# All matrix products as 64-row tiles, two side by side on different PSUM banks, pair by pair

**Profiler page.** The page is one execution under the profiler, slowest core; times in us unless marked ns, Lnnn a source line. Parts: engine busy times, 40 slices in busy tenths (PEclk is TensorE's granted clock), DMA queues, the critical chain, the costliest instruction groups (busy, mean ns, idle before and its releaser), DMA issues.

```text
span 2327.8 us, 27283 instructions
## 1 busy us (share of the span) xinstructions
PE 2295.3 (99%) x10240; PEld 1799.4 (77%) x10240; DVE 1601.6 (69%) x1789; ACT 1483.2 (64%) x1686; POOL 1318.8 (57%) x588
## 2 busy tenths in 40 slices
PE   6999999999999999999999999999999999999998
PEld 4777777777777777777777777777777777777776
DVE  8877777777777777888655556556556565565565
ACT  5777777777777777877855555545555555455553
POOL 3465565555555655556565555555655655556555
PEclk9999999999999999999999999999999999999999
DMA  4101011011010111211111111111111111111100
GB/s 92 33 17 33 19 32 33 17 33 33 17 34 23 28 33 26 52 41 29 55 37 38 31 34 28 42 35 28 35 38 30 35 28 41 35 28 37 39 14 14
DMA packets 245860, 77.21 MB, mean 33 GB/s; under 512 B 219872, under 2 KB 224224, under 8 KB 245728
## 3 DMA queue, kind: packets, MB, share of 16 engines
q1 hardware_dynamic: 244064, 75.27, 13.7%
q10 hardware_dynamic: 1664, 0.21, 0.1%
HBM read 46.07 MB, written 29.36 MB: 32 GB/s over the span
## 4 chain that ended last, share of the span: by engine, by line
PE 96%; DVE 2%; SPq 1%; issue 1%; ACT 0%; POOL 0%; DMA 0%; ACTq 0%; DVEq 0%; POOLq 0%
PE acc_a L268 29%; PE acc_b L274 19%; PE slot L218 11%; PE slot L219 10%; PE slot L223 10%; PE slot L221 10%; PE slot L233 7%; DVE mixed L527 1%; SPq L843 1%; DVE work L576 0%; DVE work L570 0%; SPq L852 0%; POOL g_lo L757 0%; DVE out_a_lo L564 0%; DMA x_raw<-in_x 0%
## 5 line engine op out<-in xcount | busy, mean ns | idle before, releaser
L757 POOL TENSOR_TENSOR g_lo<-work,g_hi 128x1024 fp32r<-128x1024 f32 x512 | 1237.9, 2432 | 997.0 <-DVE g_hi L587 479.7
L405 ACT ACTIVATE work<-slot 128x1024 f32<-128x1024 f32 x256 | 261.9, 1023 | 458.4 <-PE slot L233 429.6
L581 DVE SCALAR_TENSOR_TENSOR work<-work,slot 128x1024 f32<-128x1024 f32 x256 | 311.8, 1218 | 309.8 <-ACT work L407 308.8
L218 PE MATMUL slot<-xa_hi,in_a_hi 128*128 128x512 f32 x1024 | 422.4, 413 | 24.9 <-DVE in_a_lo L564 15.5
L570 DVE SCALAR_TENSOR_TENSOR work<-work,slot 128x1024 f32<-128x1024 int32 x256 | 309.3, 1219 | 196.0 <-ACT work L388 195.8
L219 PE MATMUL slot<-xa_hi,in_a_lo 128*128 128x512 f32 x1024 | 401.4, 392 | 0.0
L223 PE MATMUL slot<-xb,in_b_hi 128*128 128x512 f32 x1024 | 400.4, 391 | 0.0
L221 PE MATMUL slot<-xa_lo,in_a_hi 128*128 128x512 f32 x1024 | 400.0, 391 | 0.0
L388 ACT ACTIVATE work<-slot 128x1024 int32<-128x1024 f32 x256 | 260.0, 1020 | 175.1 <-PE slot L233 95.3
L587 DVE CAST g_hi<-work 128x1024 fp32r<-128x1024 f32 x256 | 264.3, 1043 | 152.6 <-PE acc_b L274 149.4
L576 DVE TENSOR_TENSOR work<-work,slot 128x1024 f32<-128x1024 f32 x256 | 309.0, 1218 | 45.4 <-ACT work L394 45.3
(11 more groups left out here) (74 smaller groups left out, 2400.8 us busy)
## 6 DMA issues: line engine op xcount, KB each, us to landing
x_raw<-mid SPq DMA_DIRECT2D x64, 256.0 KB, 2.9
mid<-y_a SPq DMA_DIRECT2D x32, 256.0 KB, 2.0
mid<-y_b SPq DMA_DIRECT2D x32, 256.0 KB, 2.4
x_t<-mid SPq DMA_DIRECT2D x64, 128.0 KB, 3.5
out<-out_t SPq DMA_DIRECT2D x128, 64.0 KB, 1.9
x_raw<-in_x SPq DMA_DIRECT2D x112, 68.0 KB, 2.5
x_raw<-in_x SPq DMA_DIRECT2D x118, 36.0 KB, 2.1
out<-out_t SPq DMA_DIRECT2D x128, 32.0 KB, 1.7
```

What stands on the lines that cost most here:

```text
L218: mm = pe.matmul(dst, lhsT=layer.in_a_hi[:, f], rhs=xa_hi[:, b, :], start=start, stop=False)
L581: dve.scalar_tensor_tensor(buf, buf, 1.0, slots[n % SLOTS][:], ALU.subtract, ALU.max).then_inc(g_ready, 1)
L757: pool.tensor_tensor(g_lo[:, n % G_BUFS, :], work[:, n % RING, :], g_hi[:, n % G_BUFS, :].bitcast(F32), ALU.subtract).then_inc(g_lo_ready, 1)
```

**Old kernel.**

| what | before |
|---|---|
| median of 3 runs | 2329.65 us |
| profiled execution, its own time | 2329.49 us |
| its span | 2327.8 us |
| PE busy | 2295.3 us (99%), 10240 matmuls |
| PEld busy (weight loads) | 1799.4 us (77%), 10240 loads |
| DVE busy | 1601.6 us (69%) |
| ACT busy | 1483.2 us (64%) |
| POOL busy | 1318.8 us (57%) |
| PE's share of the chain that ended last | 96% |
| mean granted TensorE clock | 0.998 |

**Computes.**

```python
w = softmax(weight, axis=-1)                      # 8 heads x 7 taps
out = np.einsum('hk,bskhg->bshg', w, x_unf)       # x_unf: x padded by 6, windows of 7 tokens
x = out.reshape(B * S, D)                         # 16384 x 192

def _moe_ref(x, w_in, w_out):                     # layer 1
    h = x @ w_in                                  # 192 -> 2048
    g = h * np.cos(h)
    return g @ w_out                              # 2048 -> 192

def _moe2_ref(x, w_in, w_out):                    # layer 2
    h = x @ w_in
    g = np.where(h > 0.0, h, np.exp(np.minimum(h, 0.0)) - 1.0)
    return g @ w_out
```

**Modification.** Every product of 128 rows is split into one of the lower 64 rows (`LOWER`) and one of the upper 64 (`UPPER`), each a tile of the array with its own weights. The program orders lower and upper tiles in turn, and two that stand beside each other write different banks: the two halves of a slot, or a half of a slot and an accumulator, or `acc_a` and `acc_b`. Both parts of a product go to the same bank, so a semaphore orders the lower tiles of a bank against the upper ones. One step makes the first product of pair n + 4 and the second of pair n; there are three kinds of steps, for the first pair of a tile (`opening_step`), the last (`closing_step`) and the others (`middle_step`). The last four second products of the program stay as they were, and so do the first products of the first four pairs. The loops of the other engines go pair by pair in place of the groups, and the mixing of the input on DVE is spread over the steps. The 14 mixes and the loads of a tile are the same instructions as before. GpSimd's waits for DVE's steps are laid out anew (`behind_step_of_dve`, not shown), and its `g_lo` stays one instruction a pair.

```diff
@@ -22,7 +22,7 @@
 G_BUFS = 3
 RING = 5
 SLOTS = 3
-GROUPS = ((0, 1, 2), (3, 4, 5), (6, 7))
+LEAD = 4
 
...
-        def first_products(pe, tile, pairs):
-            n = tile * PAIRS + pairs[0]
-            others = [tile * PAIRS + r for r in pairs[1:]]
-            wait_slot(pe, n)
-            if pairs[0] == 0:
-                l, t = tile // TILES, tile % TILES
+        LOWER, UPPER = slice(0, DB), slice(DB, P)
+
+        def slot_part(pe, n, rows, half, term, start=False, stop=False):
+            layer, r, b = layers[n // PAIRS1], n % PAIRS, n // PAIRS % 2
+            f = slice((2 * r + half) * P, (2 * r + half + 1) * P)
+            weights = (layer.in_a_hi, layer.in_a_lo, layer.in_a_hi, layer.in_b_hi, layer.in_b_lo)[term]
+            src = (xa_hi, xa_hi, xa_lo, xb, xb if rows is LOWER else xb_hi2)[term]
+            return pe.matmul(slots[n % SLOTS][:, half * TOK:(half + 1) * TOK], lhsT=weights[rows, f],
+                             rhs=src[rows, b, :], start=start, stop=stop)
+
+        def acc_a_part(pe, n, rows, unit, start=False, stop=False):
+            layer, k, b = layers[n // PAIRS1], n % PAIRS * 2 + unit % 2, n % G_BUFS
+            m = slice(unit % 2 * TOK, (unit % 2 + 1) * TOK)
+            weights = (layer.out_a_hi, layer.out_a_lo, layer.out_a_hi)[unit // 2]
+            src = (g_hi, g_hi, g_lo)[unit // 2]
+            return pe.matmul(acc_a[:], lhsT=weights[rows, k, :], rhs=src[rows, b, m], start=start, stop=stop)
+
+        def acc_b_part(pe, n, rows, unit, start=False, stop=False):
+            layer, k, b = layers[n // PAIRS1], n % PAIRS * 2 + unit % 2, n % G_BUFS
+            m = slice(unit % 2 * TOK, (unit % 2 + 1) * TOK)
+            src = (g_hi, g_lo)[unit // 2]
+            return pe.matmul(acc_b[:], lhsT=layer.out_b[rows, k, :, :].rearrange("p a d -> p (a d)"),
+                             rhs=src[rows, b, m], start=start, stop=stop)
+
+        def wait_first(pe, p):
+            wait_slot(pe, p)
+            if p % PAIRS == 0:
+                l, t = p // PAIRS1, p % PAIRS1 // PAIRS
                 pe.wait_ge(x_hi[l], 2 * (t + 1))
                 pe.wait_ge(xa_lo_ready[l], t + 1)
                 pe.wait_ge(xb_lo_ready[l], t + 1)
-            full_rows(pe, n, ("hi", "lo", "b"), start=True)
-            wait_slot(pe, others[-1])
-            half_rows(pe, n, stop=True).then_inc(h_ready, 1)
-            for m in others:
-                half_rows(pe, m, start=True)
-            for m in others:
-                full_rows(pe, m, ("hi", "lo", "b"), stop=True).then_inc(h_ready, 1)
+
+        def bursts(n):
+            return (PAIRS - 1) * (n // PAIRS) + n % PAIRS + 1
+
+        def middle_step(pe, n):
+            p = n + LEAD
+            wait_first(pe, p)
+            for i in range(4):
+                slot_part(pe, p, LOWER, 0, i, start=(i == 0))
+                slot_part(pe, p, UPPER, 1, i, start=(i == 0))
+            slot_part(pe, p, LOWER, 0, 4).then_inc(half0_lower, 1)
+            slot_part(pe, p, UPPER, 1, 4).then_inc(half1_upper, 1)
+            wait_g_hi(pe, n)
+            pe.wait_ge(g_free, n)
+            acc_a_part(pe, n, LOWER, 0)
+            pe.wait_ge(b_lower, n)
+            acc_b_part(pe, n, UPPER, 0)
+            acc_a_part(pe, n, LOWER, 1)
+            acc_b_part(pe, n, UPPER, 1)
+            pe.wait_ge(g_lo_ready, n + 1)
+            acc_a_part(pe, n, LOWER, 2)
+            acc_b_part(pe, n, UPPER, 2)
+            acc_a_part(pe, n, LOWER, 3)
+            acc_b_part(pe, n, UPPER, 3).then_inc(b_upper, 1)
+            acc_a_part(pe, n, LOWER, 4)
+            pe.wait_ge(half0_lower, n + 1)
+            slot_part(pe, p, UPPER, 0, 0)
+            acc_a_part(pe, n, LOWER, 5).then_inc(a_lower, 1)
+            slot_part(pe, p, UPPER, 0, 1)
+            pe.wait_ge(half1_upper, n + 1)
+            slot_part(pe, p, LOWER, 1, 0)
+            slot_part(pe, p, UPPER, 0, 2)
+            slot_part(pe, p, LOWER, 1, 1)
+            slot_part(pe, p, UPPER, 0, 3, stop=True)
+            slot_part(pe, p, LOWER, 1, 2)
+            pe.wait_ge(a_lower, bursts(n))
+            acc_a_part(pe, n, UPPER, 0)
+            slot_part(pe, p, LOWER, 1, 3, stop=True).then_inc(h_ready, 1)
+            acc_a_part(pe, n, UPPER, 1)
+            pe.wait_ge(b_upper, bursts(n))
+            for i in range(3):
+                acc_b_part(pe, n, LOWER, i)
+                acc_a_part(pe, n, UPPER, 2 + i)
+            acc_b_part(pe, n, LOWER, 3).then_inc(b_lower, 1)
+            acc_a_part(pe, n, UPPER, 5).then_inc(g_free, 1)
+
+        def opening_step(pe, n):
+            p, done = n + LEAD, n // PAIRS
+            wait_first(pe, p)
+            for i in range(2):
+                slot_part(pe, p, LOWER, 0, i, start=(i == 0))
+                slot_part(pe, p, UPPER, 1, i, start=(i == 0))
+            slot_part(pe, p, LOWER, 0, 2).then_inc(half0_lower, 1)
+            slot_part(pe, p, UPPER, 1, 2)
+            wait_g_hi(pe, n)
+            if 0 < done <= TILES:
+                pe.wait_ge(y_a_ready, done)
+            elif done > TILES:
+                pe.wait_ge(out_ready, 2 * (done - TILES) - 1)
+            acc_a_part(pe, n, LOWER, 0, start=True)
+            slot_part(pe, p, UPPER, 1, 3)
+            acc_a_part(pe, n, LOWER, 1)
+            slot_part(pe, p, UPPER, 1, 4).then_inc(half1_upper, 1)
+            acc_a_part(pe, n, LOWER, 2)
+            pe.wait_ge(half0_lower, n + 1)
+            slot_part(pe, p, UPPER, 0, 0)
+            acc_a_part(pe, n, LOWER, 3)
+            slot_part(pe, p, UPPER, 0, 1)
+            pe.wait_ge(g_lo_ready, n + 1)
+            acc_a_part(pe, n, LOWER, 4)
+            slot_part(pe, p, UPPER, 0, 2)
+            acc_a_part(pe, n, LOWER, 5).then_inc(a_lower, 1)
+            slot_part(pe, p, UPPER, 0, 3).then_inc(half0_upper, 1)
+            if 0 < done <= TILES:
+                pe.wait_ge(y_b_ready, done)
+            elif done > TILES:
+                pe.wait_ge(y_b2_ready, done - TILES)
+            pe.wait_ge(half1_upper, n + 1)
+            for i in range(3):
+                slot_part(pe, p, LOWER, 1, i)
+                acc_b_part(pe, n, UPPER, i, start=(i == 0))
+            slot_part(pe, p, LOWER, 1, 3, stop=True)
+            acc_b_part(pe, n, UPPER, 3).then_inc(b_upper, 1)
+            pe.wait_ge(half0_upper, done + 1)
+            slot_part(pe, p, LOWER, 0, 3)
+            pe.wait_ge(a_lower, bursts(n))
+            acc_a_part(pe, n, UPPER, 0)
+            slot_part(pe, p, LOWER, 0, 4, stop=True).then_inc(h_ready, 1)
+            acc_a_part(pe, n, UPPER, 1)
+            pe.wait_ge(b_upper, bursts(n))
+            for i in range(3):
+                acc_b_part(pe, n, LOWER, i)
+                acc_a_part(pe, n, UPPER, 2 + i)
+            acc_b_part(pe, n, LOWER, 3).then_inc(b_lower, 1)
+            acc_a_part(pe, n, UPPER, 5).then_inc(g_free, 1)
+
+        def closing_step(pe, n):
+            p = n + LEAD
+            wait_g_hi(pe, n)
+            for i in range(2):
+                acc_b_part(pe, n, LOWER, i)
+                acc_a_part(pe, n, UPPER, i)
+            pe.wait_ge(g_lo_ready, n + 1)
+            acc_b_part(pe, n, LOWER, 2)
+            acc_a_part(pe, n, UPPER, 2)
+            acc_b_part(pe, n, LOWER, 3).then_inc(b_lower, 1)
+            acc_a_part(pe, n, UPPER, 3)
+            wait_first(pe, p)
+            slot_part(pe, p, LOWER, 0, 0, start=True)
+            acc_a_part(pe, n, UPPER, 4)
+            slot_part(pe, p, LOWER, 0, 1)
+            acc_a_part(pe, n, UPPER, 5).then_inc(a_upper, 1)
+            for i in range(2):
+                slot_part(pe, p, LOWER, 0, 2 + i)
+                slot_part(pe, p, UPPER, 1, i, start=(i == 0))
+            slot_part(pe, p, LOWER, 0, 4).then_inc(half0_lower, 1)
+            slot_part(pe, p, UPPER, 1, 2)
+            pe.wait_ge(a_upper, n // PAIRS + 1)
+            acc_a_part(pe, n, LOWER, 0)
+            slot_part(pe, p, UPPER, 1, 3)
+            acc_a_part(pe, n, LOWER, 1)
+            slot_part(pe, p, UPPER, 1, 4).then_inc(half1_upper, 1)
+            pe.wait_ge(b_lower, n + 1)
+            for i in range(3):
+                acc_a_part(pe, n, LOWER, 2 + i)
+                acc_b_part(pe, n, UPPER, i)
+            acc_a_part(pe, n, LOWER, 5, stop=True)
+            acc_b_part(pe, n, UPPER, 3, stop=True).then_inc(g_free, 1)
+            pe.wait_ge(half0_lower, n + 1)
+            pe.wait_ge(half1_upper, n + 1)
+            for i in range(3):
+                slot_part(pe, p, LOWER, 1, i)
+                slot_part(pe, p, UPPER, 0, i)
+            slot_part(pe, p, LOWER, 1, 3, stop=True)
+            slot_part(pe, p, UPPER, 0, 3, stop=True).then_inc(h_ready, 1)
 
...
-            for n in (1, 2, 3):
+            for n in range(1, LEAD):
                 one_pair(pe, n)
-            pe.wait_ge(w_lo, IN_B_FAR + 1)
-            first_products(pe, 0, (4, 5))
-            pe.wait_ge(w_lo, OUT_B + 1)
-            for n in (0, 1, 2):
-                second_product(pe, n)
-            first_products(pe, 0, (6, 7))
```

(214 more changed lines are left out.)

**Estimate beforehand.** TensorE was taken to bound the kernel: the span of 2327.8 us less about 79 for changes of tiling gives 2249, plus about 15 for hand-overs, forecast as 2265 us, 8 times in 10 between 2243 and 2315.

**Outcome.** The edit saved 3.0% of the run time.

The changed kernel took 2260.23 us (2259.68 to 2262.23, 4 runs) against 2329.82 us before, a ratio of 0.9703 with a 95% interval of 0.9691 to 0.9715: 69.6 us less. The forecast was 2265 us, within 2243 to 2315.

The account below looks back on a forecast made before the run.

Parts of the forecast that it names:

- this term: Changes of tiling, three in each of 64 tiles: 0.41 to 0.42 us each goes away, about 79 us gained.
- Two half tiles side by side: TensorE's passes: 38 half tiles a pair run two together, so again 19 passes, at 0.227 us each.
- The step that failed: Banks passing between row groups: waits of 0 to 0.1 us at some ten hand-overs per tile, about 15 us lost.
- VectorE's work to fit: VectorE, busy 78% of layer 1 and 60% of layer 2 before: its work, spread over 4.3 us steps, fits.
- The strongest way to the other side: About ten tight hand-overs per tile each drain the array, 0.15 us: 96 us lost, kernel 2345 us; slower given 0.12.

**Why the forecast was right, and where a step of it failed.**

**The main cause: the array no longer changes between passes of 128 rows and tiles of 64.** Outside the start TensorE was the limit in both kernels, with 19 passes a pair at 0.2267 us. Before, each of three groups per tile of 512 tokens switched to 64-row tiles and back, and that cost 0.43 to 0.44 us beyond its passes. When the old order was kept and only the 64-row tiles were made passes of 128 rows, the kernel took 2360.7 us, against 2330.0 before: a whole pass a pair more (116 us) for only 30.6, so 85.5 us went with 195 changes, 0.44 each. When the new order was kept and the old mixture of sizes put into it, so that the array changed eight times a tile in place of three, it took 2466.9 us, against 2364.2 with passes of 128 rows alone: 0.43 us for each of 512. The forecast had read 0.41 to 0.42 from two places of the chain of waits, and 79 us from them; by 191 changes removed (195 less the four that stay at the start) at 0.44 it was 84. The mechanism of this term was right, and its size 5 us too small.

**The rest of the new order brings no gain.** With passes of 128 rows in both, the new order took 2364.2 us and the old 2360.7. The forecast had given it none; that it costs some us in the start was not in the forecast.

**Two half tiles side by side stay as good as one full pass.** The forecast took this from three successive passes of half tiles; it holds for 508 steps. Middle steps take 4.305 us, 19 x 0.2266. For row tiles the Trainium skill, in "TensorE: Matmul & The Clock Gate", Part 3, "The mechanism", states starts about 4 ns apart; the trace agrees within what it shows, 0 to 0.01 us apart in the middle steps.

**The step that failed: about 15 us for the hand-overs.** The forecast allowed 0 to 0.1 us at some ten hand-overs of a bank between the row groups. It set 0.45 to 0.49 us of room (three passes, 0.68, less 0.19 to 0.23 for the weight load behind the wait) against 0.49 needed, and took the 0.49 from ScalarE, which started 0.10 us after the modelled end of the tile that it waited for. The room was about right and the need too large: in the changed kernel the weight load behind such a wait starts 0.46 us after the start of the awaited tile, and with the hand-over moved closer it started 0.44 after it. So the hand-overs as the kernel has them lose nothing that could be measured: a tile of layer 1 takes 34.45 us, which is its 152 passes. The margin is small, 0.02 us before a load is late.

**What was lost instead, and luck.** About as much as the forecast allowed was indeed lost, but in two places that it put at nothing. First, a tile of layer 2 took 0.34 us above its passes, some 10 us in all. This was VectorE's transposition of `acc_a`, which stood behind a 0.73 us cast; the forecast expected VectorE's work to fit, by its busy share. With the two exchanged, the kernel took 2250.8 us in place of 2260.8, and a tile of layer 2 34.45 us. Second, the start lost some 5 us. TensorE waited 7.7 us for the input of the second tile in place of 2.8 (all its waits together 29.0 in place of 26.0), and the 5.0 us of work behind that wait ran at a granted clock of 0.50, 1.2 GHz, where the kernel before had 1.00; that costs about 2.5. No run took that wait by itself, so these 5 us are read from the traces and not shown by an experiment. The sum is 84 - 10 - 5 = 69 us, and 69.6 was measured (67.3 between the spans of the two profiled executions, the changed kernel's being the slowest of its four). That the total came near the forecast is partly luck: 5 us too few gained, and the 15 lost for other reasons than the one given.

**Why a late hand-over costs so little.** With one hand-over moved so close that only two passes (0.45 us) stand in between, a weight load behind the wait came 0.15 us late, but its tile started on time, 0.07 us behind the load in place of the usual 0.22, while the load takes 0.18. The Trainium skill says as much in "TensorE: Matmul & The Clock Gate", "Architectural detail: the array is 16× 32×32, not 1× 128×128": a matmul can begin before its weight load is complete; the trace agrees, with 0.07 us.

**The strongest way to the other side did not come.** It had been that each of ten hand-overs per tile drains the array for 0.15 us, 96 us in all. Even with the hand-over of `acc_a` one pass closer, six times a tile, the kernel took 2270.0 us, 9.8 more, not the 88 to 115 that the full weight load behind each wait would have cost. The late row group falls behind the other step by step, up to a whole pass, and from then on has its room. In layer 1 a tile took 0.12 us more, and 0.10 of it was lost at one place a tile, not at six.

**What to carry to other kernels.**

A change of tile size in the array has a price of its own, 0.43 us here, that no busy share shows: look for pieces of the chain of waits that are longer than their passes. Either gather such tiles, make them full passes if they are few, or split all the work evenly; what decides is changes x 0.43 against passes added x 0.227. When TensorE runs without gaps, look at what empties an accumulator at the end of a tile, and put it ahead of all work that only becomes ready at the same moment. And count a long wait of TensorE at more than its length: look at the granted clock of the work behind it. Here a wait of 2.8 us left the clock at 1.00, and one of 7.7 us was followed by 5.0 us at 0.50.

**What the runs showed of the hardware that was not expected.**

The two row groups are nearly separate streams: one can run a whole pass (0.22 us) behind the other, though the program orders their tiles in turn, and the steps still take 4.30 us. A wait on a tile of the other row group is met 0.44 us after the start of that tile, as the weight load behind the wait shows, and the tile of that load can follow after 0.07 us. And the number of instructions did not matter at this size: 76 matmuls and weight loads in a step of 4.305 us, one in 57 ns, left no gap.
